# Two reorderings in a fused attention and feed-forward kernel: the reciprocal ahead of the transposed low parts, and the next job's first scores ahead of the product with v

### What is the reference?

```python
# attention: 4 batches x 8 heads, 576 queries, 64 wide; s gives a bias by position
scores = scale * q @ k.T                       # scale = 1/8
cum = cumsum(maximum(s, 0))
scores = where(causal, -1e9, scores + minimum(-(cum[:, None] - cum[None, :]), 0))
attn = exp(scores - max(scores))
attn = attn / (sum(attn) + 1e-9)
x = attn @ v                                   # then [2304 tokens, 512]
h = maximum(maximum(x @ w1, x @ w2), x @ w3)   # 512 -> 768
y = h @ w_out                                  # -> 512
out = ((y @ w_a) * (y @ w_b)) @ w_out2         # 512 -> 1536 -> 512
```

### What does the change do?

In a lone slot whose job has two tiles, VectorE issues the reciprocal before the low parts of the job before instead of after them. In a half-density slot whose job has fewer than five tiles it issues it before `split_k(n + 1)`. In every half-density slot TensorE issues the first two score tiles of job n + 1 before `output(m)`, the product with v, instead of after it. No instruction is added or taken away.

```diff
@@ VectorE, alone_slot
                 neg_scores(n, 2)
+                if tile_count(n) == 2:
+                    reciprocal(n)
                 for k in range(tile_count(m)):
                     pt_lo_sub(m, k)
-                reciprocal(n)
+                if tile_count(n) > 2:
+                    reciprocal(n)
@@ VectorE, sparse_slot
                 split_q(n + 1)
                 if rows:
                     max_1(c, rows[0])
+                if tile_count(n) < QT:
+                    reciprocal(n)
                 split_k(n + 1)
                 if tile_count(m) == QT:
                     pt_lo_sub(m, 2)
                 neg_scores(n, 4)
                 for k in range(3 if tile_count(m) == QT else 1, tile_count(m)):
                     pt_lo_sub(m, k)
-                reciprocal(n)
+                if tile_count(n) == QT:
+                    reciprocal(n)
                 if rows:
                     max_2(c, rows[0])
@@ TensorE, sparse_slot
                 share(n, 2)
-                output(m)
                 for k in first_scores(n + 1):
                     scores(n + 1, k)
+                output(m)
```

### Where does the old version spend its time?

How to read it: one execution, slowest core, us unless ns; L and a number is a source line. 1 busy time by engine, 2 the same in 40 slices (tenths; PEclk the granted TensorE clock), 3 DMA queues, 4 the chain that set the end, 5 groups by cost and what they waited for, 6 DMA issues and landing times.

```text
span 978.8 us, 16853 instructions
## 1 busy us (share of the span) xinstructions
PE 920.4 (94%) x5992; PEld 903.2 (92%) x5992; DVE 676.1 (69%) x1369; ACT 482.4 (49%) x1071; POOL 349.6 (36%) x453
## 2 busy tenths in 40 slices
PE   3789899999999999999979899998999998999998
PEld 2588889999999999999979899998999998999998
DVE  6789788877666677563353598994688883688850
ACT  4778677676655556543232354442344442344420
POOL 6868654444433423411010443440144340234300
PEclk9999999999999999999999999999999998999999
DMA  3644322222221221100020333221221211121101
GB/s 114 225 152 138 96 86 71 69 74 78 64 80 39 84 65 46 53 4 27 12 108 14 130 132 97 72 70 49 93 79 61 65 44 57 52 60 50 43 1 65
DMA packets 32225, 71.42 MB, mean 73 GB/s; under 512 B 3600, under 2 KB 18032, under 8 KB 32112
## 3 DMA queue, kind: packets, MB, share of 16 engines
q1 hardware_dynamic: 32144, 70.36, 22.7%
HBM read 60.40 MB, written 9.88 MB: 72 GB/s over the span
## 4 chain that ended last, share of the span: by engine, by line
PE 85%; DVE 7%; issue 3%; ACT 2%; DMA 1%; POOL 1%; SPq 0%; DVEq 0%; ACTq 0%; POOLq 0%
PE bank L1409 24%; PE bank L1284 23%; PE bank L1416 14%; PE bank L1304 8%; PE bank L1235 6%; PE bank L1265 6%; PE bank L1251 5%; DVE w_lo_even L983 1%; DVE g_lo L1172 1%; ACT yt_hi L784 1%; DVE yt_lo L1002 0%; DMA y_raw<-in_w 0%; POOL soft L547 0%; DVE soft L937 0%; DMA qk_st<-cum_row 0%
## 5 line engine op out<-in xcount | busy, mean ns | idle before, releaser
L1284 PE MATMUL bank<-xs_hi,w_hi 128*128 128x256 f32 (+1 forms) x576 | 174.7, 303 | 7.3 <-ACT m_tmp L647 5.2
L547 POOL TENSOR_SCALAR soft<-soft,rden 128x576 f32<-128x576 f32 (+4 forms) x160 | 102.2, 658 | 216.1 <-DVE rden L923 216.1
L1284 PE MATMUL bank<-xs_hi,w_lo 128*128 128x256 f32 (+1 forms) x576 | 171.4, 297 | 0.0
L1284 PE MATMUL bank<-xs_lo,w_hi 128*128 128x256 f32 (+1 forms) x576 | 171.2, 297 | 0.0
L1284 PEld LDWEIGHTS bank<-xs_hi,w_hi 128*128 128x128 f32 x576 | 109.9, 191 | 9.0 <-issue 6.2
L937 DVE CUSTOM_DVE_ANT_0 soft<-bank,causal 64x576 f32<-64x576 f32 (+4 forms) x160 | 85.3, 540 | 46.4 <-PE bank L1235 45.1
L618 ACT ACTIVATE soft<-soft,neg_max 64x576 f32<-64x576 f32 (+4 forms) x160 | 96.0, 600 | 35.7 <-DVE neg_max L937 34.5
L1284 PEld LDWEIGHTS bank<-xs_lo,w_hi 128*128 128x128 f32 x576 | 110.2, 191 | 1.1
L1284 PEld LDWEIGHTS bank<-xs_hi,w_lo 128*128 128x128 f32 x576 | 110.0, 191 | 0.0
L946 DVE TENSOR_TENSOR pt_lo<-bank,pt_hi 128x320 fp32r<-128x320 f32 (+4 forms) x160 | 76.1, 489 | 47.4 <-ACT pt_hi L625 45.5
L1235 PE MATMUL bank<-qk_st 128*128 128x256 f32 (+4 forms) x384 | 93.1, 359 | 16.1 <-DMA qk_st<-cum_row 13.7
(11 more groups left out here) (127 smaller groups left out, 2237.9 us busy)
## 6 DMA issues: line engine op xcount, KB each, us to landing
qk_raw<-in_qk SPq DMA_DIRECT2D x32, 576.0 KB, 3.9
raw_even<-in_w SPq DMA_DIRECT2D x18, 512.0 KB, 3.8
raw_odd<-in_w SPq DMA_DIRECT2D x17, 512.0 KB, 3.5
w_raw<-in_w SPq DMA_DIRECT2D x16, 384.0 KB, 3.8
v_raw<-in_v SPq DMA_DIRECT2D x32, 160.0 KB, 2.2
y_raw<-y_dram SPq DMA_DIRECT2D x3, 1536.0 KB, 7.3
outT<-o_stage SPq DMA_DIRECT2D x24, 192.0 KB, 1.9
qk_raw<-in_qk SPq DMA_DIRECT2D x8, 256.0 KB, 3.2
```

The source lines that it names most:

```text
L547: nc.gpsimd.tensor_scalar(part, part, rden[n % 2][:, i:i + 1], 1.0, ALU.mult, ALU.mult).then_inc(prob_done, 1)
L1284: ins = nc.tensor.matmul(up_ps[g][:, 0:width1(c)], up1_w(w, f, g, kc), x[:, kc, 0:width1(c)], start=(kc == 0 and at == 0), stop=(kc == KC ...
```

### How long did it take before?

| what | value |
|---|---|
| median of 3 runs | 982.69 us |
| the profiled execution | 980.57 us, span 978.8 us |
| TensorE (PE) busy | 920.4 us, 94% |
| VectorE (DVE) busy | 676.1 us, 69% |
| ScalarE (ACT) busy | 482.4 us, 49% |
| GpSimd (POOL) busy | 349.6 us, 36% |
| chain that ended last | PE 85%, DVE 7%, issue 3%, ACT 2% |

### What was predicted before the run?

TensorE was taken as saturated behind the lone and half-density slots, so gains there pass to the end undiminished. Terms of 2, 3.5, 1.5 and 0 us gave 982.7 - 7.0 = 975.7 us, range 971.5 to 981.5.

### What happened to the run time?

New time over old: 0.9974, so close to no change.

The changed kernel takes 978.79 us, the median of 16 runs (977.24 to 981.95), against 981.46 us before, also of 16. The ratio is 0.9974, with a 95% interval of 0.9966 to 0.9982: 0.26% faster. The medians differ by 2.7 us, where 7.0 us had been forecast. The profiled execution took 977.45 us, its span is 975.7 us.

The account below looks back on a forecast made before the run.

Parts of the forecast that it names:

- TensorE's idle time before the product with v: Half-density slots: 9.3 us of TensorE waiting in 14 slots, filled by the two first scores; 5.5 us counted as gained.
- The step that failed first: Three-tile half-density slots: the earlier reciprocal only lengthens GpSimd's slack and stalls nothing, counted as 0.
- The term for the slots up to 14: Half-density slots up to 14: about 2 us gained, since VectorE, 18.68 of 20 us busy, sets the slot.
- The term for the slots behind: Half-density slots behind slot 14: 3.5 us gained, since VectorE, 16.27 of 20 us busy, has room.
- The term for slots 0 to 8: Lone slots: the earlier reciprocal starts normalisation, transposes and high part sooner, counted at 0.2 us a slot, 1.5 us.
- The rival that forecast a slower kernel: Sixteen half-density slots: later product and ScalarE copy push high and low parts back 0.3 us each; 986 us; slower 0.05.

### Why was the prediction right in direction and wrong in size?

The kernel became 2.7 us faster (ratio 0.9974, interval 0.9966 to 0.9982) where 7.0 us had been forecast. The time, 978.79 us, lies in the stated range of 971.5 to 981.5 us, in part because the kernel before takes 981.46 us over 16 runs and not the 982.69 us of three runs from which the sum started; but a gain of over 0.3% had been given 0.77, and it is 0.26%. The forecast's terms were 1.5 us for slots 0 to 8, which do attention only, and 2 and 3.5 us for the first and the later part of slots 9 to 24, which hold half of a later slot's feed-forward work. In the traces slots 0 to 8 gave nothing, slots 9 to 15 gave 0.5 us, slots 16 to 24 gave 2.7 us, and slot 25, for which there was no term, gave 0.5 us back.

The gain comes from the new order on TensorE: with that part alone the kernel took 979.56 us against 981.4, and with the whole change slots 16 to 24 took 97.25 us instead of 99.98. The largest single reason shown for its being no larger is that the earlier reciprocal made VectorE and GpSimd do their w1 subtractions at the same time, each reading two SBUF tensors: VectorE's pair took 2.16 us instead of 1.60, which cost 1.9 us in slots 10 to 13. With a wait that keeps the two apart slots 9 to 15 gave 2.2 us, which is what the forecast had for them.

**What was right.** TensorE's idle time before the product with v was real time, the two first score tiles fill it, and behind slot 26 nothing is taken back: the trace is 2.62 us ahead there and the medians differ by 2.7. (The spans of the two traces differ by 3.1 us; 0.5 us of it arise behind slot 26, where the same code took from 743.1 to 745.7 us in the traces.)

**The step that failed first: "in the three-tile half-density slots the earlier reciprocal only lengthens slack on GpSimd and should stall nothing: 0".** It moves GpSimd's whole queue, and with it two things. First, GpSimd's w1 subtraction came under VectorE's. With this reciprocal moved alone, the kernel took 982.54 us, slower than before (interval 1.0003 to 1.0021), and nine w1 subtractions on VectorE took 1107 ns instead of 856. With the whole change and GpSimd's subtraction held until VectorE's was done, the pair took 1.62 us, slots 10 to 13 36.77 us instead of 38.68, and the kernel 977.28 us. VectorE is the engine that sets these slots, so it is the worst one to lengthen. The times of slot 10 in the changed kernel fit turns. VectorE's first subtraction ends at 73.29 us, GpSimd's first at 73.89, VectorE's second at 74.43 and GpSimd's second at 75.03: from one end to the next 0.54 to 0.60 us. The two second ones (start us, us):

```profile
73.22 1.22 DVE L915 TENSOR_TENSOR w_lo<-w_raw,w_hi 128x512 fp32r<-128x512 f32 x1
...
73.85 1.19 POOL L563 TENSOR_TENSOR w_lo<-w_raw,w_hi 128x256 fp32r<-128x256 f32 x1
```

The Trainium skill says as much in "SBUF — State Buffer", section "SBUF: two separate sides": VectorE instructions with two SBUF inputs and GpSimd instructions that read SBUF take turns at a shared pair of ports, and the loser is blocked for the whole instruction. The trace agrees for two subtractions (2.16 us). Against the normalisation on GpSimd VectorE's pair took 1.60 us in the kernel before (1.00 and 0.68 us) and GpSimd bore most of the loss: its 512-column piece took a mean 1538 ns there and 691 ns in the changed kernel, where the normalisation runs earlier. The rows of both kernels from 56 to 104 us (busy us, mean ns):

```profile
L547 POOL TENSOR_SCALAR soft<-soft,rden 128x512 f32<-128x512 f32 x5 | 7.7, 1538 | 0.0
```

```profile
L547 POOL TENSOR_SCALAR soft<-soft,rden 128x512 f32<-128x512 f32 x5 | 3.5, 691 | 0.0
```

Who gets the next turn the traces do not settle: in the kernel before GpSimd's piece began at 72.26 us and VectorE's second subtraction at 72.74, yet VectorE's ended first, at 73.42 against 73.90.

Second, the same reciprocal brought GpSimd's last piece of w1 forward, for which the first feed-forward matmul of slot 15 waits. With the new order on TensorE alone TensorE stood 2.01 us for it, and slots 14 and 15 took 20.18 us; with the whole change 17.88 us. Of these 2.3 us 0.9 are a lower clock of TensorE behind the stall in that one trace (see the last section). The two effects, +1.1 and -2.3 us beside the new order on TensorE, go against each other, which is why the total hid them: there the earlier reciprocal is a gain on balance, and alone it is a loss.

**The term for the slots up to 14, 2 us.** It was right that VectorE's own chain sets those slots. Slots 10 to 13 gained only 0.14 us from the new order (37.68 to 37.54 us), slot 9 0.5 us. With the loss and the gain of the reciprocal, slots 9 to 15 together gave 0.52 us; with the collision kept off, 2.2 us.

**The term for the slots behind, 3.5 us, was mis-sized.** They gave 2.73 us. The prediction held that VectorE reduces the scores while the product runs and has room after it. It does reduce them, but its next instruction adds the product's two halves, for which it stood up to 1.5 us (10.6 us in seven slots), with the low part of h behind it. The loop through the scores was cut and one through the product remained. With the low part of h put first, TensorE's last waits in slots 18 to 22, 0.24 to 0.37 us each, fell to 0.12 us, and slots 18 to 24 took 75.34 us instead of 76.27; slots 16 to 24 then stand 3.7 us below the kernel before.

**A term that was missing: the first full slot, 25, gave back 0.52 us.** There VectorE reduces the second score tile only behind the addition and one low part of x; the product now ends later in relation to the scores, so TensorE stood 0.73 us instead of 0.27 for the maximum. With the second reduction moved ahead, in a kernel that also had the wait, h's low part first and the bias rows first, the slot took 13.90 us instead of 14.90.

**The term for slots 0 to 8 (the lone slots), 1.5 us, was nothing.** With the lone reciprocal moved alone the ratio was 1.0002 (0.9993 to 1.0011); with it left out of the change the ratio was 0.9972, the same within the intervals as the 0.9974 with it. The prediction took a 0.68 us wait ahead of the reciprocal as time to be gained. But when the reciprocal was moved VectorE stood 2.6 us in seven places for the exponentials (0.3 us before), and TensorE waited for bias rows and for GpSimd's split of v. Issuing the bias rows earlier made the kernel faster by itself (979.79 us, ratio 0.9989, interval 0.998 to 0.9997), and with both it took 981.96 us (ratio 1.0007): the queue of bias loads is not what absorbed the gain. What does limit that stage was not settled.

**The rival that forecast a slower kernel,** the later product holding back ScalarE's exponentials by 0.3 us in each slot, did not come about: slots 18 to 24 became shorter by 0.32 us each. Its first step is there, for VectorE waits 10.6 us for ScalarE's copy of the other half, but it costs less than the new order gives.

### What carries over to other kernels?

- An earlier start for one instruction moves everything queued behind it on the engine that waits for it. List what that queue will then run beside, above all VectorE and GpSimd instructions that both read two SBUF tensors; a wait that keeps them apart (one line here) took slots 10 to 13 from 38.68 to 36.77 us.
- When a loop is cut at one edge, look at the next instruction in the consumer's order: VectorE was freed of one wait and stood at the next with ready work behind it. Reordering so that ready work comes first, here and in the first slot of the next stage, took the kernel from 0.9974 to 0.992 of the time before, together with that wait and the earlier bias loads.
- Judge a reordering by its parts and by the start of each slot, not by busy shares: the reciprocal of slots 9 to 15 cost 0.9 us alone at the start of slot 26 and gained 1.1 us beside the new order on TensorE. The total of one trace says less, for the same code behind slot 26 took from 743.1 to 745.7 us.

### What did the runs show of the hardware?

A stall can cost more than itself. With the new order on TensorE alone, TensorE was busy 2.02 of the 4 us from 108 to 112 us (the 2.01 us stall), and from 113 us its granted clock fell, to 0.50 in the microsecond from 114: the lower level, 1.2 GHz. The windows:

```profile
108.00:112.00 4.00, 2.02 (x13) 1.50 (x11) 3.90 (x12) 2.55 (x7) 3.15 (x5) 1.00 0.57 182
...
113.00:117.00 4.00, 4.00 (x22) 4.00 (x22) 1.94 (x5) 2.23 (x3) 1.53 (x3) 0.57 0.16 46
```

TensorE counts as fully busy there with 22 matmuls in 4 us, where the kernel before ran 37 in the same window at a granted 1.00. The 256-column matmuls started 0.21 us apart instead of 0.12. Slot 15 took 9.47 us with no idle time, against 8.56 in the changed kernel: 0.9 us more, on top of the stall. It is one trace; the kernel before, with a stall of 1.12 us at this place, kept a granted 1.00 there. The Trainium skill ("TensorE: Matmul & The Clock Gate", section "Part 1: The HAM clock gate") says that a monitor of TensorE's recent activity sets this clock; the trace agrees.
